# Moving layer 1's means of squares, and the making of layer 2's token mixes, in a fused attention and two-layer kernel

### What does this kernel compute?

```python
def _attn_ref(r, k, v, w, u) -> np.ndarray:          # (4, 8, 768, 48)
    for t in range(S):
        kt, vt, rt = (k[:, :, t], v[:, :, t], r[:, :, t])
        cur = np.einsum('bhd,bhe->bhde', u[None] * kt, vt)
        y[:, :, t] = np.einsum('bhd,bhde->bhe', rt, state + cur)
        state = w[None, :, :, None] * state + np.einsum('bhd,bhe->bhde', kt, vt)

def _moe_ref(x, w1, w2, w3, w_out) -> np.ndarray:    # 3072 tokens, 384 -> 768 -> 384
    h = np.maximum(np.maximum(x @ w1, x @ w2), x @ w3)
    return (h @ w_out).astype(np.float32)

def _moe2_ref(x, w_gate, w_val, w_out, rms_g) -> np.ndarray:   # 384 -> 1536 -> 384
    rms = np.sqrt(np.mean(x * x, axis=-1, keepdims=True) + 1e-06)
    xn = x / rms * rms_g
    g = xn @ w_gate
    silu = g * (1.0 / (1.0 + np.exp(-g)))
    val = xn @ w_val
    return (silu * val @ w_out).astype(np.float32)
```

### Which lines change?

The first two means of squares stand one and two products later in the last group, and the roots, reciprocals and norms behind them follow. The wait for all of layer 1's last block before layer 2 becomes three waits at single products. The last block's sums of squares go from VectorE to GpSimd, and its mean from behind p7 to behind p14 of unit 1, with the table of the square root loaded ahead. GpSimd also takes the low parts of the opening's last four mixes. For later sets the norm starts in unit 2 and is done at the start of unit 5; the sums are reordered, with a third temporary xq and without the two-step p4b, and the high and low parts are respread over units 6, 7 and 0.

```diff
@@
 PLACES += [((0, "w1"), (1, "w1"), (1, "w3"), (2, "w3"), (3, "w1"), (3, "w3"), (4, "w1"), (4, "out"))] * 4
 
 
-MEANS = {(0, "out"): 0, (1, "w2"): 1, (3, "w2"): 2, (4, "w2"): 3, (5, "w2"): 4}
+MEANS = {(1, "w2"): 0, (1, "out"): 1, (3, "w2"): 2, (4, "w2"): 3, (5, "w2"): 4}
 
 
 def slots(g):
@@
 FILL = {"p6": 1, "p1": 1, "p3": 1, "p12": 1, "p7": 2, "p14": 1, "p11": 1, "p9": 1}
 ORDERS = [OPENING] + [STEADY] * (NS - 1)
 PLAIN = {"p8": (0, 1), "p10": (1, 1), "p7": (2, 0), "p9": (0, 0)}
-SUM_OPS = [("p15", "p6", "p3", "t0", "t1", "p1", "p5", "t2", "p12", "p14", "p4", "p4b")]
-SUM_OPS += [("p15", "p6", "t0", "t1", "p1", "p5", "p3", "t2", "p12", "p14", "p4", "p4b")] * (NS - 1)
-SUM_FOR = {"p2": "t1", "p13": "t2", "p11": "t0", "p4": "p4b"}
+SUM_OPS = [("p15", "p6", "p3", "t0", "t1", "p1", "p5", "t2", "p12", "p4", "p14")]
+SUM_OPS += [("p15", "p6", "t0", "t1", "p1", "t2", "p5", "p3", "p12", "p4", "p14")] * (NS - 1)
+SUM_FOR = {"p2": "t1", "p13": "t2", "p11": "t0"}
 
 RESULTS = (("e", 0, 1, "p8"), ("d", 2, 1, "p10"), ("b", 1, 1, "p13"), ("g", 1, 0, "p4"), ("c", 2, 0, "p11"), ("a", 0, 0, "p9"))
 
@@
     return len(SUM_OPS[s]) * s + SUM_OPS[s].index(op) + 1
 
 
-HI_AT = {6: {"p12": (0, 1), "p11": (2, 3)},
-         7: {"p2": (4,), "p8": (5, 6), "p13": (7, 8)},
-         0: {"p15": (9,), "p6": (10,), "p3": (11,), "p12": (12,), "p7": (13, 14)}}
-LO_AT = {6: {"p7": (0, 1)},
-         7: {"p15": (2, 3), "p3": (4,), "p7": (5, 6)},
-         0: {"p15": (7, 8, 9), "p3": (10,), "p7": (11, 12), "p13": (13,), "p14": (14,)}}
-FIRST_HI = {"p15": (12, 13), "p3": (14,)}
-FIRST_LO = {"p15": (8, 9), "p1": (10,), "p12": (11,), "p10": (12,), "p7": (13,), "p8": (14,)}
+HI_AT = {6: {"p15": (0,), "p3": (1,), "p10": (2, 3)},
+         7: {"p1": (4,), "p8": (5, 6), "p12": (7, 8), "p14": (9, 10)},
+         0: {"p3": (11,), "p12": (12, 13), "p7": (14,)}}
+LO_AT = {6: {"p3": (0,), "p7": (1,), "p14": (2,), "p11": (3,)},
+         7: {"p3": (4,), "p12": (5,), "p7": (6,), "p14": (7,), "p11": (8,), "p9": (9,)},
+         0: {"p15": (10,), "p8": (11,), "p12": (12,), "p7": (13,), "p14": (14,)}}
+FIRST_HI = {"p3": (13, 14)}
+FIRST_LO = {"p15": (10,)}
+LATE = 11
+NORM_AT = [(2, x) for x in ("p3", "p7", "p14")] + [(i, x) for i in (3, 4) for x in ("p15", "p6", "p3", "p7", "p14")] + [(5, "p15")]
 
 
 def mixes_at(table, n, name):
@@
         tail_r = sb(ctx, "tail_r", [P, 6, GT2], F32R)
         rms, ssh, ssl = tail_f[:, 0:4, :], tail_r[:, 4, :], tail_r[:, 5, :]
         vx = sb(ctx, "vx", [P, 1, GT2])[:, 0, :]
+        xq = sb(ctx, "xq", [P, 1, GT2])[:, 0, :]
+        temps = {"t0": xt[:, 0, :], "t1": xt[:, 1, :], "t2": xq}
         spots_h = [xh1[:, c, :] for c in range(KC)] + [XRh[:, c, :] for c in range(11)] + [xh0[:, c, :] for c in range(KC)] + [ssh, tail_r[:, 2, :]]
         spots_sum = [xl1_sum[:, c, :] for c in range(KC)] + [XRl_sum[:, c, :] for c in range(11)] + [xl0_sum[:, c, :] for c in range(KC)] + [tail_f[:, 5, :], tail_f[:, 3, :]]
         spots_l = [xl1[:, c, :] for c in range(KC)] + [XRl[:, c, :] for c in range(11)] + [xl0[:, c, :] for c in range(KC)] + [ssl, tail_r[:, 3, :]]
@@
 
                 b11, b21, b31 = (x2[:, c, tokens(2 * s)] for c in range(KC))
                 b12, b22, b32 = (x2[:, c, tokens(2 * s + 1)] for c in range(KC))
-                t0, t1 = xt[:, 0, :], xt[:, 1, :]
+                t0, t1, t2 = (temps[x] for x in ("t0", "t1", "t2"))
                 pool.wait_ge(normed, KC * (2 * s + (1 if (s, op) == (0, "p15") else 2)))
                 if op in MIXES:
                     to = spots_sum[SPOTS[s][op]]
@@
                     last = nc.gpsimd.tensor_tensor(t0, b21, b22, ALU.add)
                 if op == "t1":
                     if s > 0:
-                        pool.wait_ge(mix_ready, made(s - 1, "p13"))
+                        pool.wait_ge(mix_ready, made(s - 1, "p5"))
                     pool.wait_ge(xt_ready, summed(s, "t0"))
                     last = nc.gpsimd.tensor_tensor(t1, t0, b11, ALU.subtract)
                 if op == "p5":
                     pool.wait_ge(xt_ready, summed(s, "t1"))
                     last = nc.gpsimd.tensor_tensor(to, t1, b12, ALU.subtract)
                 if op == "t2":
-                    pool.wait_ge(xt_ready, summed(s, "p5"))
-                    pool.wait_ge(mix_ready, made(s, "p2"))
-                    last = nc.gpsimd.tensor_tensor(t1, b31, b32, ALU.add)
+                    if s > 0:
+                        pool.wait_ge(mix_ready, made(s - 1, "p13"))
+                    last = nc.gpsimd.tensor_tensor(t2, b31, b32, ALU.add)
                 if op == "p12":
                     pool.wait_ge(xt_ready, summed(s, "t2"))
-                    last = nc.gpsimd.tensor_tensor(to, t1, b12, ALU.add)
+                    last = nc.gpsimd.tensor_tensor(to, t2, b12, ALU.add)
                 if op == "p4":
-                    pool.wait_ge(xt_ready, summed(s, "t2"))
-                    last = nc.gpsimd.tensor_tensor(to, t1, b11, ALU.add)
-                if op == "p4b":
-                    pool.wait_ge(xt_ready, summed(s, "p4"))
-                    to = spots_sum[SPOTS[s]["p4"]]
-                    last = nc.gpsimd.tensor_tensor(to, to, b12, ALU.add)
+                    pool.wait_ge(xt_ready, summed(s, "p12"))
+                    last = nc.gpsimd.tensor_tensor(to, spots_sum[SPOTS[s]["p12"]], b11, ALU.add)
                 last.then_inc(xt_ready, 1)
+
+            def low_tokens(s, name):
+
+                pool.wait_ge(mix_hi, made(s, name))
+                pool.wait_ge(mix_ready, made(s, name) - 1)
+                spot = SPOTS[s][name]
+                op = SUM_FOR.get(name, name)
+                if name in PLAIN:
+                    c, half = PLAIN[name]
+                    of = x2[:, c, tokens(2 * s + half)]
+                else:
+                    of = temps[op] if op[0] == "t" else spots_sum[spot]
+                nc.gpsimd.tensor_tensor(spots_l[spot], of, spots_h[spot].bitcast(F32), ALU.subtract).then_inc(mix_ready, 1)
 
             def product(n, j):
 
@@
             for b in range(4):
                 add_squares(b, 0)
                 add_squares(b, 1)
-            for op in SUM_OPS[0][:4]:
-                token_sum(0, op)
+            token_sum(0, "p15")
             add_squares(4, 0)
             add_squares(4, 1)
-            for op in SUM_OPS[0][4:]:
+            for op in SUM_OPS[0][1:]:
                 token_sum(0, op)
+            for name in OPENING[LATE:]:
+                low_tokens(0, name)
             for n in range(UNITS):
                 s, i = divmod(n, HALF)
                 u = n // 2
+                last = s + 1 == NS
                 if n % 2 == 0:
                     product_low(u - 1, 2)
-                    if i == 0 and s > 0:
-                        for op in ("p14", "p4", "p4b"):
-                            token_sum(s, op)
-                    if i == 6 and s + 1 < NS:
-                        for op in ("p15", "p6"):
+                    if i == 6 and not last:
+                        for op in ("p6", "t0", "t1", "p1"):
                             token_sum(s + 1, op)
                     product_low(u - 1, 3)
-                    if i == 6 and s + 1 < NS:
-                        for op in ("t0", "t1", "p1"):
-                            token_sum(s + 1, op)
+                    if i == 6 and not last:
+                        token_sum(s + 1, "t2")
                     product_low(u - 1, 4)
                     if n < F2 // 2:
                         low_out(n)
+                    if n == 0:
+                        add_squares(NG2 - 1, 0)
+                        add_squares(NG2 - 1, 1)
                 else:
                     product_low(u - 1, 5)
-                    if i == 7 and s + 1 < NS:
-                        for op in ("p5", "p3"):
+                    if i == 7 and not last:
+                        for op in ("p5", "p3", "p12"):
                             token_sum(s + 1, op)
                     if n < F2 // 2:
                         low_out(n)
                     product(n, 0)
-                    if i == 7 and s + 1 < NS:
-                        for op in ("t2", "p12"):
-                            token_sum(s + 1, op)
+                    if n == 1:
+                        product_low(u, 0)
+                    if i == 7 and not last:
+                        token_sum(s + 1, "p4")
                     product(n, 1)
-                    product_low(u, 0)
+                    if n > 1:
+                        product_low(u, 0)
+                    if i == 5 and not last:
+                        token_sum(s + 1, "p15")
                     product(n, 2)
-                    product_low(u, 1)
+                    if i < 7:
+                        product_low(u, 1)
                     product(n, 3)
                     product(n, 4)
                     product(n, 5)
+                    if i == 7:
+                        product_low(u, 1)
+                        if not last:
```

(94 more changed lines are left out.)

### Where does the old version spend its time?

One profiled execution on the slowest core, in us unless ns is written; L12 is line 12 of the kernel. 1 busy time (PEld: TensorE's weight loads), 2 busy tenths in 40 slices (PEclk: granted clock), 3 DMA queues, 4 the chain that ended last, 5 costly groups with the idle time before them and its releaser, 6 DMA issues.

```text
span 831.9 us, 13780 instructions
## 1 busy us (share of the span) xinstructions
PE 804.4 (97%) x5076; PEld 650.3 (78%) x5076; DVE 487.1 (59%) x821; ACT 374.1 (45%) x812; POOL 461.1 (55%) x407
## 2 busy tenths in 40 slices
PE   9999999999999999979988999989999998999998
PEld 7799987787877887768756888767888776888886
DVE  6776554544654554357586765785675676544451
ACT  4655443443453443354565353543524454443343
POOL 4524485485586474235517648685264785634636
PEclk8999999999999999999999999999999999999999
DMA  8823525536426523305033452223442332243401
GB/s 265 266 76 110 147 100 185 169 108 196 159 89 212 173 83 124 124 0 191 1 113 114 153 189 95 96 95 104 172 182 95 113 150 107 105 171 117 169 1 76
DMA packets 55427, 108.05 MB, mean 130 GB/s; under 512 B 4896, under 2 KB 40800, under 8 KB 55360
## 3 DMA queue, kind: packets, MB, share of 16 engines
q1 hardware_dynamic: 48352, 86.68, 30.8%
q10 hardware_dynamic: 7008, 20.50, 6.6%
HBM read 85.53 MB, written 20.45 MB: 127 GB/s over the span
## 4 chain that ended last, share of the span: by engine, by line
PE 74%; POOL 11%; issue 7%; DVE 4%; ACT 2%; DMA 1%; SPq 1%; POOLq 0%; DVEq 0%; ACTq 0%
PE h_b L918 6%; PE h_b L920 6%; PE h_b L919 6%; PE h_b L791 6%; PE h_b L792 5%; PE h_b L793 5%; PE h2y_b L791 5%; PE h2y_b L792 5%; PE h2y_b L793 5%; PE y_b L791 3%; PE y_b L792 3%; PE y_b L793 3%; PE at_b L777 3%; PE at_b L754 3%; POOL x L682 3%
## 5 line engine op out<-in xcount | busy, mean ns | idle before, releaser
L791 PE MATMUL h_b<-xh,Wh 128*128 128x512 f32 (+1 forms) x246 | 92.2, 375 | 0.5 <-DVE Wl L1418 0.4
L690 POOL TENSOR_TENSOR hl<-x,hh 128x512 fp32r<-128x512 f32 x48 | 62.1, 1295 | 54.4 <-ACT hh L1240 54.3
L792 PE MATMUL h_b<-xl,Wh 128*128 128x512 f32 (+1 forms) x246 | 89.2, 362 | 0.0
L793 PE MATMUL h_b<-xh,Wl 128*128 128x512 f32 (+1 forms) x246 | 88.7, 361 | 0.0
L918 PE MATMUL h_b<-XRh,Wh 128*128 128x512 f32 x200 | 79.9, 399 | 8.6 <-ACT hB L1284 2.4
L920 PE MATMUL h_b<-XRh,Wl 128*128 128x512 f32 x200 | 78.0, 390 | 0.0
L919 PE MATMUL h_b<-XRl,Wh 128*128 128x512 f32 x200 | 77.9, 390 | 0.0
L1363 DVE COPY_PREDICATED A<-mask,at_b 128x512 f32<-128x512 uint32 x46 | 34.2, 743 | 69.9 <-issue 48.7
L1000 ACT ACTIVATE A<-ident,cur 128x128 f32<-128x128 f32 x192 | 61.3, 392 | 19.2 <-DVE cur L1347 18.2
L547 POOL TENSOR_TENSOR rd<-rbuf,PR 112x256 f32<-112x256 f32 x47 | 41.4, 880 | 42.9 <-PE at_b L785 31.5
L918 PEld LDWEIGHTS h_b<-XRh,Wh 128*128 128x128 f32 x200 | 37.5, 187 | 24.1 <-DVE XRl L1547 6.7
(11 more groups left out here) (293 smaller groups left out, 2225.1 us busy)
## 6 DMA issues: line engine op xcount, KB each, us to landing
Wh<-mix_hi_dram SPq DMA_DIRECT2D x24, 960.0 KB, 4.7
Wl<-mix_lo_dram SPq DMA_DIRECT2D x24, 960.0 KB, 6.7
mix_hi_dram<-whi ACTq DMA_DIRECT2D x8, 960.0 KB, 4.4
kbuf<-in_kT SPq DMA_DIRECT2D x24, 256.0 KB, 3.8
rbuf<-in_rT SPq DMA_DIRECT2D x24, 256.0 KB, 4.6
knbuf<-in_k SPq DMA_DIRECT2D x24, 192.0 KB, 2.6
vbuf<-in_v SPq DMA_DIRECT2D x24, 192.0 KB, 5.1
x<-in_wA SPq DMA_DIRECT2D x6, 768.0 KB, 8.2
```

The lines of the kernel that those rows point to most:

```text
L690: nc.gpsimd.tensor_tensor(slots_l[k % 3], tile(2 * u + 1, RESULTS[j][0]), slots_h[k % 3].bitcast(F32), ALU.subtract).then_inc(prod_lo, 1)
L791: nc.tensor.matmul(bank[:, 0:n], hi, xhi, start=first, stop=False)
L792: nc.tensor.matmul(bank[:, 0:n], hi, xlo, start=False, stop=False)
L793: return nc.tensor.matmul(bank[:, 0:n], lo, xhi, start=False, stop=last)
```

### What were the times without the change?

| | |
|---|---|
| median of 3 runs | 834.34 us (833.47 to 834.79) |
| profiled execution: its time, its span | 833.62 us, 831.9 us |
| mean granted TensorE clock | 0.994 |
| TensorE (PE) busy | 804.4 us, 97% |
| VectorE (DVE) busy | 487.1 us, 59% |
| ScalarE (ACT) busy | 374.1 us, 45% |
| GpSimd (POOL) busy | 461.1 us, 55% |

### What happened to the run time?

New time over old: 0.9861, so faster.

The kernel with the change took 824.14 us in the median of 4 runs (820.53 to 884.95) against 834.57 us before. The ratio is 0.9861, with a 95% interval of 0.9827 to 0.9896. One of the four, 884.95 us at a granted clock of 0.846, is a disturbed run and is left out of the ratio; the median of the other three is 823.87 us. The profiled execution took 820.53 us, with a span of 818.8 us, 13.1 us less than before; it is the fastest of the four, so the profile shows somewhat more (13.1 us) than the ratio does (11.6 us).

The account below looks back on a forecast made before the run. The prediction took TensorE to bound the kernel, busy 804.4 of 831.9 us, so only idle and low-clock time could be won. Its terms, 6.2 + 1.0 + 1.5 + 1.5 = 10.2 us off 834.3, gave 824.1 us, range 818.5 to 831.5.

Parts of the forecast that it names:

- The first two means: Layer 1's two earliest means of squares, one or two products later: 4.5 us of waits and 1.7 of low clock, 6.2 us.
- The prediction's way to a slower kernel: Layer 1's later normalisation delays GpSimd's eleven sums and unit 0's mixes, clock falling: 12 us lost, 836.5 us; slower 0.06.
- The entry: Entry into layer 2: the 1.4 us wait for all of layer 1's maxima, split over three products, gives 1.0 us.
- Units 0 and 1: Layer 2's opening, 411 to 453 us: moving VectorE work to GpSimd and ScalarE's x2 copy wins 1.5 of 6.3 us idle.
- The two changes of tokens: Layer 2, 515 to 560 and 660 to 705 us: earlier norms and a third temporary win 1.5 us of idle 3.4 and 3.7.

Follow-up runs that it names:

- the layer 1 part alone: Only the first two means of squares and the roots, reciprocals and norms behind them placed later, against the kernel before: 832.48 us, ratio 0.9991.

### Why was the prediction right, and where its terms were not?

The prediction gave 824.1 us in 818.5 to 831.5; 824.14 us was measured (ratio 0.9861 to the kernel before). The total and the direction held; that they met so closely is luck. The sum added four terms, 6.2 us for the waits before the first two means of squares and the low clock behind them, 1.0 for the entry into layer 2, 1.5 for units 0 and 1, and 1.5 for the two places where layer 2 goes over to its next tokens. The last was a third of what it measured, the first does not stand by itself, a new wait of 3.1 us in unit 2 was not in the sum, and neither was what about half the gain hangs on, the place of one pair of additions on GpSimd. These errors nearly cancelled.

**The main cause.** In layer 1's last group TensorE stood 4.5 us before two means of squares. Placing these later frees it, but what it needs at the entry into layer 2, the maxima of layer 1's last block, hangs on GpSimd: ScalarE's copy of the last w1 product stands in order behind a cast that needs GpSimd's chain of token sums. With the means alone placed later, TensorE was ready for layer 2 5.4 us sooner, and the sum that the cast needs came only 2.7 us sooner. The wait at the entry grew from 1.4 to 4.0 us, 1.1 us of wait came at the fifth mean, and 6.8 us at half speed cost about 2.9 us (an estimate); the kernel took 832.48 us against 833.02 (ratio 0.9991, interval 0.9975 to 1.0007).

The whole change keeps the gain because GpSimd adds the fifth block's squares early, in time in which it waits for the norm anyway (7.1 us with the means alone placed later), so that its chain, and ScalarE's casts behind it, are done sooner: the sum that the cast needs starts at 395.3 us in the trace after, against 400.9 with the means alone placed later and 403.6 before. With only that order put back, the whole change's ratio rose from 0.9854 to 0.9936 (6.8 us); with only the means put back, to 0.9922 (5.7 us). Each of the two parts is worth about 6 us when the other is there; the means without the rest of the opening measured 0.7 us, which is not clear of zero. That both are needed is shown by undoing each. That they are enough is not: the third temporary, which ends GpSimd's 2.0 us of standing for the temporary of t2, was in both of these kernels and was not tried alone. The ratios carry intervals of some 1.5 to 3 us each, and the two kernels with a part put back ran on another chip than the whole change they are set against, so these sizes are good to about 3 us. Beside this, the later sets' part alone is worth 4.4 us (829.06 us, ratio 0.9947).

**Step by step.**

- *The first two means.* The prediction took back 6.2 us, 4.5 of waits and 1.7 of low clock. The waits are gone as it said, and in the whole change undoing this costs 5.7 us. As a term that stands by itself it is wrong: alone it measured 0.7 us. Both means stand two products later, not one and two: in the traces eighteen matmuls, or 4.1 us, for each. The prediction's way to a slower kernel, a later norm that hands the delay to GpSimd's sums and unit 0, is of the kind that happens without the earlier squares, though it made the kernel no slower and the wait stood at the entry. Its price of 12 us is not worked out from anything, and 834.3 + 12 - 10 is 836.3 us, not 836.5. The 1.7 us of clock were also not certain: in the whole change with the means put back, with the same two waits of 2.4 and 2.1 us, the clock stayed full there.
- *The entry.* The prediction counted 1.0 of the 1.4 us of wait for the maxima, since the wait is split over three products. It went altogether. The second maximum ends at 401.66 us in the trace after, before the first product of layer 2 at 402.4 us. So here the split of the wait is not what counts, the maxima are simply there. That is read from the trace; the split was not tried alone.
- *Units 0 and 1.* The prediction counted 1.5 us of 6.3 idle. It was not measured alone. In the trace most of the small waits of units 0 and 1 are gone, but unit 2 has one of 3.1 us and 3.4 us at half speed behind it. The wait stands there in each of the four traces that have the new units 0 and 1, the low clock in three of them.
- *The two changes of tokens.* The prediction counted 1.5 us, because "the same work only moves". This was the term most under-sized: with the later sets' part alone the kernel took 829.06 us, ratio 0.9947, or 4.4 us. The traces agree, with idle time of 3.4 and 3.7 us that became 1.5 and 0.9, 4.7 us less in all. It was not only the amount of work that TensorE waited for. In each change of tokens its two longest waits, 1.2 and 0.9 us of the 3.4 or 3.7, were for a copy by which ScalarE empties one of TensorE's result buffers (a bank); the copy stood in order behind a cast, and this behind a late sum of GpSimd, in the first case the two-step sum of p4. After the change the first is 0.6 us in one change of tokens and gone in the other, and the second is gone in both. The earlier norm is not the reason; alone it gave a ratio of 0.9999 (0.9982 to 1.0015). How the gain divides between the temporary, the order of the sums, the one-step p4 and the places of the casts stays open.
- *Not foreseen:* the 3.1 us in unit 2, 1.5 us at the fifth mean, and 1.1 us of wait for GpSimd's low part near the end, where by the code the last unit follows the new order although there are no next tokens. The last is in the traces of the later sets' part alone and of the whole change, and not in that of the kernel before.

By the ratio the change gave 11.6 us where 10.2 were forecast. As a rough account, the two changes of tokens brought 4.4 instead of 1.5 us, and undoing the means costs 5.7 where 6.2 were counted, both net of new waits; what is left for the entry and units 0 to 2 is 11.6 - 4.4 - 5.7 = 1.5 instead of 2.5 us. The parts do not simply add up, and each is good to 2 or 3 us, so this last number is an estimate that cannot be told from nothing.

The wait of 3.1 us in unit 2 was read but not taken apart. In the trace after, its chain runs through GpSimd (from the longest pieces in order of time):

```profile
426.35 1.30 POOL x L695
...
429.62 2.55 POOL x L695 x2
...
433.80 2.50 POOL x L695 x2
436.42 0.70 DVE hB L1625
```

Unit 1's products on GpSimd run one after the other from 426 to 437 us, and VectorE waits for a tile that they free; what would shorten this was not tried.

### What carries over to other kernels?

A wait taken off the bottleneck engine is a gain only as far as the chains that it meets next come sooner too. Here 4.5 us were taken off and 0.7 measured, because the next join came only 2.7 us sooner. Before moving such a wait, look up when the next input arrives and on which engine it hangs. Look for time in which the engine of that chain stands idle for an input and put its independent work there, ahead of the chain and not in its midst. In engines that work in order, ask of each late cast what stands behind it: a copy that empties the matmul's bank does not belong behind a cast that waits for a third engine.

### What did the runs show of the hardware?

- The granted clock does not answer to the same waits in the same way every time. In the kernel before, with waits of 2.4 and 2.1 us whose ends are 7 us apart, it fell to half for 3.4 us behind the second. With the later sets' part alone, and with the earlier norm alone, it fell behind the first, of 2.4 us. In the whole change with the means put back, which has the same two waits, it stayed at 1.00. With the single wait of 3.1 us in unit 2 a fall of 3.4 us stood in three traces of four; with the wait of 4.0 us at the entry (the layer 1 part alone) there were 6.8 us at half speed, from 1 us before the wait's end. In these stretches a matmul started every 0.43 us instead of every 0.23, at the lower of its two levels (1.2 instead of 2.4 GHz).
- VectorE and GpSimd slow each other. In layer 1's tail of the kernel after, both subtract or add two tiles from SBUF, the on-chip memory that holds the tiles (first GpSimd, then VectorE):

```profile
391.70 1.74 POOL L664 TENSOR_TENSOR XRl_sum<-xt,x 128x512 f32<-128x512 f32 x1
393.40 1.75 POOL L668 TENSOR_TENSOR xq<-x 128x512 f32<-128x512 f32 x1
```

```profile
392.21 1.77 DVE L1578 TENSOR_TENSOR XRl<-xt,XRh 128x512 fp32r<-128x512 f32 x1
393.91 0.68 DVE L1431 TENSOR_TENSOR hB<-h2y_b,hB 128x512 f32<-128x512 f32 x1
```

GpSimd's sum takes 1.74 us instead of the 1.28 us that a sum of this size took with VectorE idle, in the kernel with the layer 1 part alone; VectorE's subtraction takes 1.77 instead of 0.69 (the latter in the same trace at 402.96 us, with GpSimd idle). A maximum with one operand in PSUM, where TensorE writes, keeps its 0.68 us beside GpSimd's sum at 393.91. The Trainium skill, page "SBUF — State Buffer", section "SBUF: two separate sides", says that the two engines share a pair of ports as an exclusive lock, which a VectorE operation with two inputs in SBUF needs too against a GpSimd operation that reads SBUF; the operations that slow down here are those. The times fit turns: VectorE's subtraction ends 0.54 us after GpSimd's first sum, and GpSimd's next sum 1.17 us after that subtraction, each a little under the operation's time alone. The eleven sums of the chain took 18.0 us in this trace, where at 1.29 us each they would be 14.2, so the price of an operation has to be read where it will run.
